# Rounding and splitting the activation ahead of a step's carried work, in a fused linear-attention and two-layer feed-forward kernel

**Trace summary.** The page is one execution under the profiler, slowest core; times in us unless marked ns, Lnnn a source line. Parts: engine busy times, 40 slices in busy tenths (PEclk is TensorE's granted clock), DMA queues, the critical chain, the costliest instruction groups (busy, mean ns, idle before and its releaser), DMA issues.

```text
span 1073.3 us, 23672 instructions
## 1 busy us (share of the span) xinstructions
PE 959.5 (89%) x8864; PEld 774.0 (72%) x8864; DVE 621.5 (58%) x1054; ACT 498.5 (46%) x1397; POOL 261.1 (24%) x175
## 2 busy tenths in 40 slices
PE   0254888898989899989999999999999999999998
PEld 0143666676867677777778888888888888888887
DVE  7995777767787678768755333434333343433433
ACT  2154556565556465555665545544233232332322
POOL 8561754616151432325100002242000000000000
PEclk9999889899999899999999999999999999999999
DMA  8325344423334233423250131230101010010000
GB/s 245 94 63 136 88 102 122 99 62 95 89 69 119 40 86 69 121 40 91 63 102 13 35 118 32 93 112 9 51 1 59 0 49 10 0 59 0 30 1 30
DMA packets 63558, 72.30 MB, mean 67 GB/s; under 512 B 31840, under 2 KB 46560, under 8 KB 62048
## 3 DMA queue, kind: packets, MB, share of 16 engines
q1 hardware_dynamic: 49744, 59.40, 20.8%
q10 hardware_dynamic: 13712, 11.50, 3.9%
HBM read 55.93 MB, written 14.94 MB: 66 GB/s over the span
## 4 chain that ended last, share of the span: by engine, by line
PE 76%; DVE 13%; issue 6%; ACT 3%; DMA 2%; SPq 0%; DVEq 0%; ACTq 0%
PE acc_ps L876 12%; PE acc_ps L878 11%; PE acc_ps L880 11%; PE h_ps L858 11%; PE h_ps L860 11%; PE h_ps L859 11%; DVE rkw L485 5%; PE a_ps L792 3%; DVE totals L470 3%; PE y_ps L831 1%; DVE e_rk L483 1%; PE a_ps L802 1%; PE y_ps L836 1%; PE a_ps L785 1%; PE a_ps L816 1%
## 5 line engine op out<-in xcount | busy, mean ns | idle before, releaser
L548 DVE TENSOR_TENSOR g_lo<-h_ps,g_hi 128x512 fp32r<-128x512 f32 x192 | 132.3, 689 | 200.6 <-ACT g_hi L715 200.6
L858 PE MATMUL h_ps<-x_hi,win_hi 128*128 128x512 f32 x576 | 227.2, 394 | 19.8 <-DVE x_lo L528 11.1
L876 PE MATMUL acc_ps<-g_hi,wout_hi 128*128 128x512 f32 x576 | 236.8, 411 | 0.0
L878 PE MATMUL acc_ps<-g_lo,wout_hi 128*128 128x512 f32 x576 | 228.0, 396 | 0.0
L880 PE MATMUL acc_ps<-g_hi,wout_lo 128*128 128x512 f32 x576 | 227.6, 395 | 0.0
L860 PE MATMUL h_ps<-x_hi,win_lo 128*128 128x512 f32 x576 | 225.5, 391 | 0.0
L715 ACT CAST g_hi<-h_ps 128x512 fp32r<-128x512 f32 x192 | 112.7, 587 | 242.5 <-PE acc_ps L880 202.7
L859 PE MATMUL h_ps<-x_lo,win_hi 128*128 128x512 f32 x576 | 225.2, 391 | 0.0
L858 PEld LDWEIGHTS h_ps<-x_hi,win_hi 128*128 128x128 f32 x576 | 109.3, 190 | 47.6 <-issue 14.8
L876 PEld LDWEIGHTS acc_ps<-g_hi,wout_hi 128*128 128x128 f32 x576 | 110.1, 191 | 29.0 <-issue 7.1
L541 DVE TENSOR_TENSOR h_ps<-h_ps,g 128x512 f32<-128x512 f32 x96 | 67.1, 699 | 109.3 <-ACT g L706 109.3
(11 more groups left out here) (84 smaller groups left out, 1031.7 us busy)
## 6 DMA issues: line engine op xcount, KB each, us to landing
rkw<-dt_dram SPq DMA_DIRECT2D x46, 288.0 KB, 5.1
nat<-nat_dram SPq DMA_DIRECT2D x10, 1152.0 KB, 7.6
stage<-wt_dram SPq DMA_DIRECT2D x20, 384.0 KB, 3.4
a_sb<-coef_dram SPq DMA_DIRECT2D x384, 2.0 KB
v_sb<-v_dram SPq DMA_DIRECT2D x24, 192.0 KB, 5.3
stage<-wt_dram ACTq DMA_DIRECT2D x12, 384.0 KB, 4.1
x_dram<-yt ACTq DMA_DIRECT2D x96, 48.0 KB, 1.7
z_dram<-ys SPq DMA_DIRECT2D x6, 768.0 KB, 4.2
```

Of the source, the lines that this page charges most:

```text
L548: nc.vector.tensor_tensor(g_lo[:, f % 2], h_ps[f % 2][:], g_hi[:, f % 2].bitcast(F32), ALU.subtract).then_inc(S["g_lo_ready"], 1)
L858: nc.tensor.matmul(h_ps[f % 2][:], win_hi[:, p, c, cols], x_hi[:, c], start=(c == 0), stop=False)
L876: nc.tensor.matmul(acc_ps[m][:], wout_hi[:, f // 2, f % 2, cols], g_hi[:, f % 2], start=(f == 0), stop=False)
L878: nc.tensor.matmul(acc_ps[m][:], wout_hi[:, f // 2, f % 2, cols], g_lo[:, f % 2], start=False, stop=False)
```

**Timings so far.**

| | before |
|---|---|
| profiled execution, us | 1075.11 |
| its span, us | 1073.3 |
| TensorE busy, us (share) | 959.5 (89%) |
| VectorE busy, us (share) | 621.5 (58%) |
| ScalarE busy, us (share) | 498.5 (46%) |
| GpSimd busy, us (share) | 261.1 (24%) |
| 130 to 514 us, sums of four stretches: TensorE / VectorE / ScalarE busy, us | 350.8 / 291.0 / 216.7 |
| mean granted TensorE clock | 0.982 |

**Computes.**

```python
def _attn_ref(r, k, v, w, u):                  # B, H, S, D = 4, 8, 768, 48
    for t in range(S):
        cur = einsum('bhd,bhe->bhde', u[None] * kt, vt)
        y[:, :, t] = einsum('bhd,bhde->bhe', rt, state + cur)
        state = wt[:, :, :, None] * state + einsum('bhd,bhe->bhde', kt, vt)

def _moe_ref(x, w_in, w_out):                  # 3072 tokens, 384 -> 2048 -> 384
    h = x @ w_in
    g = np.where(h > 0.0, h, np.exp(np.minimum(h, 0.0)) - 1.0)
    return g @ w_out

def _moe2_ref(x, w_in, w_out):
    h = x @ w_in
    return (h * (1.0 / (1.0 + np.exp(-h)))) @ w_out

# out = _moe2_ref(_moe_ref(tokens of _attn_ref))
```

**Change tried.** ScalarE rounds the activation (`high_g`) before the slot's copies instead of after them. VectorE forms the low part (`low_g`) after the state update, but before the step's scaled products (`double`) and sums (`sums`) instead of behind them. No operation is added or taken away.

```diff
@@ -562,12 +562,13 @@
                         gate(1 if last else layer, n + 1, f + 2 - FC)
                     for t, b, s in carried_slots(layer, i, f):
                         update(i + t, b, s)
-                        double(i + t, b, s)
-                        sums(i + t, b, s)
                     if f < FC - 2:
                         low_g(n, f + 2)
                     elif not end:
                         low_g(n + 1, f + 2 - FC)
+                    for t, b, s in carried_slots(layer, i, f):
+                        double(i + t, b, s)
+                        sums(i + t, b, s)
                 if end:
@@ -727,10 +728,10 @@
                     if f < FC - 2 or not end:
                         expo(*follow)
+                    if f < FC - 2 or not end:
+                        high_g(*follow[1:])
                     for t, b, s in carried_slots(layer, i, f):
                         slot(i + t, b, s)
-                    if f < FC - 2 or not end:
-                        high_g(*follow[1:])
                     for k in weight_steps(layer, first, last, f):
                         load_later(k)
```

**Outcome.** Slower: a run takes 9.7% more time than it did.

The kernel after took 1182.73 us (median of four runs, 1178.03 to 1185.96) beside 1077.9 us before: a ratio of 1.0973, 95% interval 1.0929 to 1.1018. It is 105 us slower; 71 us were forecast, and the time lies above the range that was given.

A forecast was written before the change was run, and what follows sets the result against it. TensorE was taken to set the pace behind the first hundred microseconds. 57 + 15 to 20 - 6.8 made about 70 us slower: 1149 us predicted, 1116 to 1176 in 8 of 10 cases.

The forecast's parts named there:

- ScalarE's part: First layer, 38 odd slot steps: copies behind the cast end late, TensorE waits about 1.5 us each, 57 us.
- VectorE's part: Scaled products behind the low part delay the transposes 1.5 to 2 us in 19 batches; 15 to 20 us counted.
- 6.8 given back: TensorE's wait for the low part, 6.8 us in 7 waits, is what the change can give back.
- The overlap that was assumed: About half of some 30 us of added transpose waits overlaps TensorE's waits for the copies in odd steps.
- The way to a time that isn't slower: ScalarE and VectorE lag TensorE, so the cast finds the down products over: about 1071 us; faster by over 0.5% 0.03.

**Why the forecast had the direction but not the size.**

**The main cause.** The change is 105 us slower because two instructions that must wait for another engine were put in front of work that does not have to. The cast (`high_g(f + 2)`) overwrites the half of g_hi that step f's down products still read, so it can only run when they are through; the low part (`low_g(f + 2)`) must wait for the cast. Before, ScalarE's slot copies and VectorE's scaled products ran inside these waits. In the kernel after, the cast waited 209.8 us for the down products in 66 waits, and TensorE's key-value products waited 77.9 us in 38 waits for the copies behind the cast, where one had waited 3.1 us before. Each half of the change was run alone: ScalarE's cost 50 us (1128.0 us), VectorE's 58 us (1136.05 us), and both 105 us (1182.73 us beside 1077.9). Where an instruction of the same size stood in the new place without that wait, the cost was 12 us for ScalarE (1090.1 us) and 11 us for VectorE (1093.7 us ahead of the scaled products, 1082.8 behind, both with the real low part left out). So about 38 of 50 and, as an estimate from two differences, 47 of 58 us are the wait; the rest is the place itself.

**Right: ScalarE's part.** The forecast said that the copies would end about 1.5 us after TensorE needs them, in each of 38 odd steps, 57 us. With ScalarE's half alone the key-value products waited 63.3 us in 38 waits. 7 us came back because the slower TensorE waited less for VectorE (transposes 17.4 us, before 24.3). The Trainium skill, in "TensorE: Matmul & The Clock Gate", section "Architectural detail: the array is 16× 32×32, not 1× 128×128", says that ScalarE's and VectorE's queues are strictly first in, first out; the trace agrees: in one step of the kernel after, the copies' input was ready at 322.72, the cast ahead of them started at 325.08 when the down products were through, and the copies started at 325.57.

**The step that failed: VectorE's part, mis-sized.** The forecast saw that VectorE would be held by the low part, and priced that at 15 to 20 us after overlap, from the transposes alone; with the 57 us for ScalarE and 6.8 given back that makes 65 to 70 us, and it took the upper end. With the low part alone moved, it costs 58 us: the transposes of 18 batches wait 72 us, where 9 waited 24 us before, and TensorE's busy time is 15 us longer at a lower granted clock. On top of ScalarE's part it costs 54.7 us (1182.73 - 1128.0), about three times the term of the sum. In the old order the low part stood last and VectorE's wait for the cast fell in time with nothing behind it but the next gate; in the new order each wait delays a step's scaled products, and three steps' delays add up before the transposes that need the last of them. In one batch with the low part alone moved they were 1.71, 2.66 and 0.22 us, and the transposes, which had not waited before, waited 1.94 us. VectorE's wait for the cast grew from 65.6 us in 34 waits (115 to 640 us) to 169.3 us in 83 (115 to 690 us).

**The overlap that was assumed did not exist in the time.** About half of VectorE's cost was to vanish behind ScalarE's. It did not: 50 + 58 = 108, measured 105. Only the transposes' own wait behaved so: VectorE's half added 48 us to it alone and 23 us on top of ScalarE's half. In time it added 54.7 us on top of ScalarE's half, and the traces show some 50 of them in three places: the transposes waited 40.2 us instead of 17.4; the key-value products 77.9 instead of 63.3, with waits up to 5.3 us instead of 1.9; and 96 instead of 33 down products ran at the lower clock, 63 x 0.20 = 13 us. The transposes' growth from the kernel before to the kernel after, 15.9 us, lies within the forecast 15 to 20, but that is no proof of the term: the same delay cost time in two other places, which the forecast did not count.

The first of these places, the key-value products, is seen in the kernel after, where VectorE comes late to the gate (the instruction that ends the activation, L538):

```profile
332.87 0.69 DVE L548 TENSOR_TENSOR g_lo<-h_ps,g_hi 128x512 fp32r<-128x512 f32 x1 [1.89 <-ACT g_hi L716]
...
336.69 1.07 POOL L357 TENSOR_TENSOR nat<-nat,tot 128x384 f32<-128x384 f32 x1
336.81 1.50 DVE L485 TENSOR_TENSOR rkw<-rkw,totals 112x512 f32<-112x512 f32 x1
...
338.37 0.68 DVE L485 TENSOR_TENSOR rkw<-rkw,totals 112x512 f32<-112x512 f32 x1
338.97 0.69 DVE L538 SCALAR_TENSOR_TENSOR h_ps<-h_ps,g 128x512 f32<-128x512 f32 x1
...
339.69 0.58 ACT L716 CAST g_hi<-h_ps 128x512 fp32r<-128x512 f32 x1 [4.18 <-DVE h_ps L538]
...
341.49 1.64 ACT L638 COPY a_sb<-a_ps 64x256 f32<-64x256 f32 x7
343.24 0.38 PE L817 MATMUL a_ps<-v_sb,ktok 128*48 128x48 f32 x8 [3.28 <-issue]
```

The low part waits 1.89 us and pushes back the scaled products, and these push back the gate; the cast waits 4.18 us for the gate, the copies for the cast, and TensorE 3.28 us for the copies. (One scaled product took 1.50 us here beside GpSimd's, which adds to the delay.)

**Missing from the sum: the clock.** No term stood for it. 57 more down products than before ran at the lower level, 11 us: the count in the trace times the difference in spacing. More waits alone did not bring this here: ScalarE's half by itself, with 38 new waits of at most 1.9 us, had 33 such products, fewer than the 39 of before; VectorE's half by itself, whose transposes wait up to 9.7 us, had 78. No run held the clock apart, so its share is counted and not shown by an experiment.

**Right but small.** The 6.8 us that TensorE waited for the low part went away as forecast. The way to a time that isn't slower, in which the down products are over when the cast comes up, did not happen: in the first layer the cast waited 209.8 us in 66 waits for them.

**What to carry to other kernels.**

Before an instruction is moved forward in an engine's queue, list every wait it carries, the one for its output buffer's last reader too, and ask what will stand behind it in the queue while it waits. Price each engine's half of a change by following its delay to every engine that waits for it, over all steps that add up before one release, and do not assume that two halves overlap: here they added up almost exactly. When the row of a wait names no releaser, look for the instruction that ended just before its end.

**What the runs showed of the hardware.**

A down product took 0.63 us at the lower granted clock and 0.39 us at the higher. In the kernel after, the low level appeared in some of the steps behind TensorE waits of 1.5 to 7 us, not in all: after the wait of 1.76 us at 350.56 six of nine products were long ones, after the wait of 1.76 us at 321.07 none.

VectorE's scaled product of 112x512 took 0.68 us alone and 1.50 us while one of GpSimd's products ran. The Trainium skill, in "SBUF — State Buffer", section "SBUF: two separate sides", says that a VectorE instruction with two SBUF inputs and a GpSimd instruction that reads SBUF share a pair of ports under an exclusive lock, so that one blocks while the other holds it; the rows above agree, with the long product beginning inside GpSimd's (336.69 to 337.76) and the short one after it.
